# First products of a hidden block from 20 block products, in a kernel of linear attention and two feed-forward networks

### Which function is being tuned?

```python
def _attn_ref(q, k, v, beta):          # 4 x 8 heads, 768 steps, head size 48
    for t in range(S):
        y[:, :, t] = np.einsum('bhd,bhde->bhe', q[:, :, t], state)
        v_old = np.einsum('bhde,bhd->bhe', state, kt)
        state = state + bt[:, :, :, None] * np.einsum('bhd,bhe->bhde', kt, vt - v_old)

def _moe_ref(x, w_gate, w1, w2):       # 3072 tokens, 384 wide, 8 experts, 1024 hidden
    P = np.exp(logits)                 # logits = x @ w_gate, minus their maximum
    for _ in range(8):
        P /= P.sum(1, keepdims=True) + 1e-09
        P /= P.sum(0, keepdims=True) + 1e-09
        P *= N / E
    for e in range(E):
        h = np.maximum(x @ w1[e], 0.0)
        out += P[:, e:e + 1] * (h @ w2[e])

def _moe2_ref(x, w_in, w_out):         # 384 wide, 2048 hidden
    h = x @ w_in
    return (h * np.cos(h)) @ w_out
```

### What was edited?

For experts 1 to 7 the two slots of a unit become one scheme for the whole product of 4 x 3 weight blocks by 3 x 2 token blocks, in 19 steps of one block product and one of them of two (20 in place of 22). Its sums: 18 of weight blocks per unit (128x128, GpSimd), 13 of token blocks per pair of tiles (16 forms, VectorE), and on the results 9 copies out of PSUM (ScalarE) and 15 sums (VectorE) per unit. The eight cells of the result (hidden chunk by tile) go through a ring of four buffers into the second products, which lie as single thirds (three matmuls each) between the first products, 24 per unit. y stays in PSUM over both halves of an expert and is weighted and added once per expert. The weight blocks are loaded by four DMAs per unit. The 16 forms need 16 slots of high and low parts, so tiles of acc are stored to DRAM and brought back, the forms of the next pair are made ahead and partly kept in DRAM, and the second network takes its tiles in another order.

```diff
--- before.py
+++ after.py
...
 PAIRS = NT // 2
 UNITS = 2 * (N_EXP - 1)
 ALL_UNITS = PAIRS * UNITS
...
+ALL_EXPERTS = PAIRS * (N_EXP - 1)
+BLOCKS = 20
+F0, A42, F2, F3, F4, A22, F6, A41, A33, F8, F9, A32, F11, F12, F13, F14, A12, A13, A11, F18 = range(BLOCKS)
+A21, A23, A31, A43 = F2, F6, F9, F18
+RAW_GROUPS = ((A42, 2), (A22, 4), (F9, 2), (A12, 4))
+BLOCK_SUMS = 18
+UP_CHUNKS = BLOCKS * P // TILE
 DOWN_CHUNKS = CH * D_MODEL // TILE
...
+FORMS = 16
+X0, X1, X2, X3, X4, X5, X6, X12, X32, X8, X10, X11, X21, X14, X15, X18 = range(FORMS)
+E11, E21, E31, E12, E22, E32 = range(6)
+FORM_SUMS = 13
+PRODUCTS = (((F0, X0),), ((A42, X1),), ((F2, X2),), ((F3, X3),), ((F4, X4),), ((A22, X5),), ((F6, X6),),
+            ((A41, X12), (A33, X32)), ((F8, X8),), ((F9, X12),), ((A32, X10),), ((F11, X11),), ((F12, X32),),
+            ((F13, X21),), ((F14, X14),), ((A12, X15),), ((A13, X6),), ((A11, X2),), ((F18, X18),))
+ANEW = (0, 1, 3, 4, 7, 10, 12, 17)
+PARTS_UP = len(PRODUCTS)
+COPIES, SUMS, CELLS = 9, 15, 8
+COPIED_OF = {0: 1, 1: 2, 2: 3, 3: 4, 7: 5, 8: 6, 9: 7, 13: 8, 14: 9}
+SUMMED_OF = {4: 1, 5: 2, 6: 3, 10: 7, 11: 8, 12: 9, 15: 11, 16: 12, 17: 14, 18: 15}
+CELL_AT = ((1, 1), (2, 1), (3, 1), (1, 0), (0, 1), (0, 0), (2, 0), (3, 0))
+HI_OF = (1, 3, 4, 2, 5, 6, 7, 8)
+THIRDS = (1, 1, 1, 2, 1, 1, 1, 2, 1, 1, 1, 1, 2, 1, 1, 2, 1, 2, 1)
+SPARE = 6
+OWN = ((6, 7, 9, 8, 0, 1, 2, 3, 4, 5, 18, 10, 20, 11, 19, 21),)
+FREE = (tuple(range(12, 18)), OWN[0][10:])
+OWN += (FREE[0] + OWN[0][:10],)
+OWN += (FREE[1] + OWN[1][:10],)
+FIRST_ORDER = (X0, X1, X3, X4, X5, X6, X8, X10, X2, X12, X32, X11, X21, X14, X15, X18)
+EARLY_FORMS = 8
+LATER_ORDER = (X0, X1, X2, X6, X12, X8, X10, X11, X32, X21, X18, X14, X15)
+POOL_FORMS = (X3, X4, X5)
+LATE_FORMS = ((X6, X12, X8, X10, X11), (X18, X14, X15), (X21, X32))
+TILE_AT = (4, 5, 2, 3, 0, 1)
...
+    def expert_of(i, e):
+        return i * (N_EXP - 1) + e - 1
...
+    def block_of(t, buf, n):
+        return t[buf][:, n * P:(n + 1) * P]
...
+    def wait_cell_used(engine, x, half, c):
+        if half == 1 and c == 4:
+            engine.wait_ge(mo["y_out"], 6 * x + DC)
+        elif half == 1 and c == CELLS - 1:
+            engine.wait_ge(mo["y_out"], 6 * x + 2 * DC)
...
+            engine.wait_ge(mo["used"], 14 * x + 8 * half + c + 1 - (half == 1 and c > 4))
...
         def load_up(p, buf):
...
+            at = 0
+            for first, n in RAW_GROUPS:
+                sp.dma_start(uraw[buf][:, first * P:(first + n) * P], wcat[p, :, at:at + n * P]).then_inc(mo["up_loaded"], 16)
...
+        def unit(i, e, half):
+            u, x = unit_of(i, e, half), expert_of(i, e)
+            following, buf = 2 * e + half + 1, (u + 1) % 2
+            if following == PASSES1:
+                following = 2
+            opens, closes = e == 1, e == N_EXP - 1
+            if u > 0:
+                sp.wait_ge(mo["up_parts"], PARTS_UP * u)
+                if u + 1 < ALL_UNITS:
...
+        def wait_read(u, p):
+            if p in COPIED_OF:
+                pe.wait_ge(mo["copied"], COPIES * u + COPIED_OF[p])
+            else:
+                pe.wait_ge(mo["summed"], SUMS * u + SUMMED_OF[p])
...
+        def third(x, half, n, opening=False):
+            c, d = divmod(n, DC)
+            u = 2 * x + half
+            j, k = CELL_AT[c]
+            if d == 0:
+                pe.wait_ge(mo["cell_lo"], CELLS * u + c + 1)
+                if c < 2:
+                    pe.wait_ge(mo["down_lo"], DOWN_CHUNKS * u + c + 2)
+            first = half == 0 and c in (0, CH - 1)
+            last = half == 1 and c in (CH, CELLS - 1)
+            if first and opening:
+                pe.wait_ge(s["y_evac"], 6 + 2 * NT * DC)
+                if c == CH - 1:
+                    pe.wait_ge(s["pt_read"], 2)
+            elif first:
+                pe.wait_ge(mo["y_weighed"], 6 * (x - 1) + (0 if k == 1 else DC) + d + 1)
+            y = yps[k][d][:, :]
+            w_h = dhi[half][:, j * D_MODEL + d * P:j * D_MODEL + (d + 1) * P]
+            w_l = dlo[half][:, j * D_MODEL + d * P:j * D_MODEL + (d + 1) * P]
+            pe.matmul(y, w_h, hhi[:, c % CH, :], start=first, stop=False)
+            pe.matmul(y, w_h, hlo[:, c % CH, :], start=False, stop=False)
+            mm = pe.matmul(y, w_l, hhi[:, c % CH, :], start=False, stop=last)
+            if last:
+                mm.then_inc(mo["y_out"], 1)
+            elif d == DC - 1:
+                mm.then_inc(mo["used"], 1)
+        def unit(i, e, half, new_forms=False, opening=False, left=None):
+            u, x = unit_of(i, e, half), expert_of(i, e)
+            done, known = 0, []
+            for p in range(PARTS_UP):
+                bank = hps[(p + half) % 2]
+                if left is not None and p < 2:
+                    pe.wait_ge(s["h_split"], p + 1 + 2 * NT * CH)
+                elif p < 2:
+                    wait_read(u - 1, p + PARTS_UP - 2)
                 else:
...
+                    wait_read(u, p - 2)
+                for n, (w, k) in enumerate(PRODUCTS[p]):
+                    if w % CH == 0:
+                        pe.wait_ge(mo["up_lo"], UP_CHUNKS * u + w // CH + 1)
+                    if new_forms and k not in known:
+                        known.append(k)
+                        wait_form(i, k)
+                    x_h, x_l = form_hi(i, k), form_lo(i, k)
+                    w_h, w_l = block_of(uhi, half, w), block_of(ulo, half, w)
+                    pe.matmul(bank[:, :], w_h, x_h, start=p in ANEW and n == 0, stop=False, skip_group_check=True)
+                    pe.matmul(bank[:, :], w_h, x_l, start=False, stop=False, skip_group_check=True)
+                    mm = pe.matmul(bank[:, :], w_l, x_h, start=False, stop=True, skip_group_check=True)
+                mm.then_inc(mo["up_parts"], 1)
+                if left is not None and p < 3:
+                    left[p]()
+                for n in range(THIRDS[p]):
+                    if p >= 10:
+                        third(x, half, done - 3 * CH, opening)
+                    elif left is None:
+                        third(x if half else x - 1, 1 - half, 3 * CH + done, opening)
+                    done += 1
...
+        def keep(u, p, to, bank):
+            act.wait_ge(mo["up_parts"], PARTS_UP * u + p + 1)
+            act.activation(to, bank[:, :], ACT.Copy).then_inc(mo["copied"], 1)
+        def relu_of(u, x, half, c, count, opening=False):
+            act.wait_ge(mo["summed"], SUMS * u + count)
+            if opening and c < CH:
+                act.wait_ge(s["y_done"], 3 + 2 * NT * DC)
             else:
...
+                wait_ring(act, x, half, c)
+            act.activation(hhi[:, c % CH, :], cell_sum[c], ACT.Relu).then_inc(mo["cell_hi"], 1)
+        def unit(i, e, half, opening=False, after_switch=False, before_switch=False, ending=False, x2=False):
+            u, x = unit_of(i, e, half), expert_of(i, e)
+            banks = (hps[half], hps[1 - half])
+            if opening:
+                act.wait_ge(mo["x_chain"], FORM_SUMS)
+                act.wait_ge(s["h_split"], 2 + 2 * NT * CH)
+            else:
+                act.wait_ge(mo["cell_lo"], CELLS * u - 3)
+            keep(u, 0, t22, banks[0])
+            keep(u, 1, t42, banks[1])
+            if not opening:
+                act.wait_ge(mo["cell_lo"], CELLS * u)
+            keep(u, 2, t41, banks[0])
+            if after_switch:
+                late_hi(i, X32, 2)
+                late_hi(i, X21, 2)
+            keep(u, 3, t21, banks[1])
+            if not opening:
                 for chunk in range(DOWN_CHUNKS):
                     down_hi(u, half, chunk)
...
+            if after_switch:
+                late_hi(i, X18, 1)
+                late_hi(i, X14, 1)
+                late_hi(i, X15, 1)
+            if before_switch:
+                act.wait_ge(mo["x_chain"], FORM_SUMS * (i + 2))
+                for k in range(SPARE):
+                    split_form(i + 1, k)
+            if x2:
+                for t in range(2):
+                    x2_hi(t)
+            keep(u, 7, c7, banks[1])
+            keep(u, 8, t31, banks[0])
+            relu_of(u, x, half, 0, 4, opening)
+            keep(u, 9, t32, banks[1])
+            relu_of(u, x, half, 3, 6, opening)
+            relu_of(u, x, half, 1, 7, opening)
+            if not ending:
+                for chunk in range(4):
                     up_hi(u + 1, 1 - half, chunk)
...
+            act.wait_ge(mo["cell_lo"], CELLS * u + 2)
+            keep(u, 13, t11, banks[1])
+            relu_of(u, x, half, 2, 10, opening)
+            keep(u, 14, t12, banks[0])
+            if not ending:
+                up_hi(u + 1, 1 - half, 4)
+            else:
+                for chunk in range(NT // 2):
+                    split_hi(0, chunk, STAGED, 0)
+            if before_switch:
+                for k in LATE_FORMS[0]:
+                    late_hi(i + 1, k, 0)
+            relu_of(u, x, half, 4, 11)
+            relu_of(u, x, half, 5, 13)
```

(267 more changed lines are left out.)

501 lines of the change are left out of this document (257 added, 244 removed).

### What did one profiled run look like?

One profiled execution on the slowest core, in us unless ns is written; L12 is line 12 of the kernel. 1 busy time (PEld: TensorE's weight loads), 2 busy tenths in 40 slices (PEclk: granted clock), 3 DMA queues, 4 the chain that ended last, 5 costly groups with the idle time before them and its releaser, 6 DMA issues.

```text
span 2185.0 us, 40999 instructions
## 1 busy us (share of the span) xinstructions
PE 2121.3 (97%) x15633; PEld 1750.0 (80%) x15633; DVE 1275.0 (58%) x1992; ACT 1004.3 (46%) x1712; POOL 1084.7 (50%) x878
## 2 busy tenths in 40 slices
PE   7888999999999999999999999999999999999999
PEld 6767778878888888788888887888888878888887
DVE  8888825455444454564445444544544458777777
ACT  4555443234434343353434343444434447666665
POOL 1000010457877787787778778877877750000000
PEclk7699999999999999999999999999999999999999
DMA  5434434132112221321222122122211210000001
GB/s 142 112 86 107 119 95 161 66 94 65 55 45 67 61 59 53 106 53 44 67 60 60 53 67 60 51 64 67 53 55 65 53 58 15 15 14 15 0 15 72
DMA packets 72280, 140.35 MB, mean 64 GB/s; under 512 B 7264, under 2 KB 47520, under 8 KB 72160
## 3 DMA queue, kind: packets, MB, share of 16 engines
q1 hardware_dynamic: 72160, 138.65, 22.5%
HBM read 120.43 MB, written 13.47 MB: 61 GB/s over the span
## 4 chain that ended last, share of the span: by engine, by line
PE 89%; DVE 7%; issue 2%; ACT 1%; DMA 1%; SPq 0%; DVEq 0%; ACTq 0%
PE h L968 5%; PE h L969 5%; PE h L970 5%; PE p_h L968 4%; PE p_h L969 4%; PE p_h L970 4%; PE cy_y_y L1032 3%; PE cy_y_y L1031 3%; PE cy_y_y L1033 3%; PE am_y L1032 3%; PE am_y L1033 3%; PE am_y L1031 3%; PE h L887 2%; PE h L888 2%; PE h L889 2%; PE p_h L887 2%
## 5 line engine op out<-in xcount | busy, mean ns | idle before, releaser
L1659 POOL TENSOR_TENSOR acc<-acc,py 128x512 f32<-128x512 f32 x252 | 338.3, 1370 | 44.2 <-DVE py L2082 43.0
L1479 ACT ACTIVATE hhi<-sums 128x512 fp32r<-128x512 f32 x252 | 159.1, 632 | 372.1 <-PE cy_y_y L1033 180.4
L1648 POOL TENSOR_TENSOR ulo<-uraw,uhi 128x512 fp32r<-128x512 f32 x210 | 310.4, 1507 | 6.9 <-ACT uhi L1436 6.9
L2071 DVE SCALAR_TENSOR_TENSOR hlo<-sums,hhi 128x512 fp32r<-128x512 f32 x252 | 241.8, 960 | 114.1 <-ACT hhi L1479 114.1
L1479 ACT ACTIVATE hhi<-h 128x512 fp32r<-128x512 f32 x84 | 50.4, 600 | 401.6 <-PE h L970 401.6
L1626 POOL TENSOR_TENSOR wlo<-stage,whi (+1 forms) x30 | 38.5, 1296 | 358.3 <-ACT whi L1279 352.9
L2071 DVE SCALAR_TENSOR_TENSOR hlo<-h,hhi 128x512 fp32r<-128x512 f32 x84 | 58.0, 691 | 265.4 <-ACT hhi L1479 265.4
L968 PE MATMUL h<-xhi,uhi 128*128 128x512 f32 x504 | 197.2, 391 | 6.6 <-DVE hlo L2071 5.7
L970 PE MATMUL h<-xhi,ulo 128*128 128x512 f32 x504 | 196.6, 390 | 0.0
L969 PE MATMUL h<-xlo,uhi 128*128 128x512 f32 x504 | 196.6, 390 | 0.0
L1676 POOL TENSOR_TENSOR uraw<-uraw 128x256 f32<-128x256 f32 x42 | 31.9, 759 | 322.2 <-DMA uraw<-wcat 322.2
(11 more groups left out here) (345 smaller groups left out, 5441.9 us busy)
## 6 DMA issues: line engine op xcount, KB each, us to landing
uraw<-wcat SPq DMA_DIRECT2D x42, 768.0 KB, 4.3
draw<-wcat SPq DMA_DIRECT2D x42, 768.0 KB, 4.3
pb<-p_scratch SPq DMA_DIRECT2D x48, 256.0 KB, 6.6
kq<-kqt SPq DMA_DIRECT2D x48, 192.0 KB, 3.5
stage<-wcat SPq DMA_DIRECT2D x10, 768.0 KB, 4.5
v<-vrow SPq DMA_DIRECT2D x24, 192.0 KB, 4.0
kb<-krow SPq DMA_DIRECT2D x24, 192.0 KB, 3.8
acc<-yT SPq DMA_DIRECT2D x144, 32.0 KB, 2.4
```

The costliest lines, as they stand in the source:

```text
L1479: act.activation(hhi[:, cell, :], came, ACT.Relu).then_inc(mo[name], 1)
L1648: pool.tensor_tensor(ulo[buf][:, c], uraw[buf][:, c], uhi[buf][:, c].bitcast(F32), ALU.subtract).then_inc(mo["up_lo"], 1)
L1659: pool.tensor_tensor(y, y, py[:, d, :], ALU.add).then_inc(mo["y_added"], 1)
L2071: dve.scalar_tensor_tensor(out=hlo[:, cell, :], in0=came, scalar=0.0, in1=hhi[:, cell, :].bitcast(F32), op0=ALU.max, op1=ALU.subtract).the ...
```

### How fast was the old version?

| | |
|---|---|
| median of the timed runs | 2181.84 us |
| the profiled execution's own time | 2187.01 us |
| span of its trace | 2185.0 us |
| TensorE matmul (PE) busy | 2121.3 us, 97%, 15,633 matmuls |
| VectorE (DVE) | 1275.0 us, 58% |
| ScalarE (ACT) | 1004.3 us, 46% |
| GpSimd (POOL) | 1084.7 us, 50% |
| chain that ended last | PE 89%, DVE 7%, issue 2%, ACT 1%, DMA 1% |

### What did the forecast say?

TensorE's matmuls were taken to bound the kernel where the change acts. 2182 - 57 (matmuls) + 15 (waiting) + 10 (switches of pairs, start, second network's first tiles) = 2150 us; predicted 2149 us, range 2126 to 2174.

### What happened to the run time?

The edit cost 3.8% of the run time.

The changed kernel takes 2265.57 us, the median of four runs (2259.56 to 2268.73), against 2181.30 us for the kernel before: a ratio of 1.0383, 95% interval 1.0360 to 1.0406. It is 84 us slower, where 33 us of gain were forecast.

The account below looks back on a forecast made before the run.

Parts of the forecast that it names:

- Fewer matmuls: First products on TensorE: 20 x 3 matmuls per unit in place of 22 x 3, removing 252 on the end-setting chain, 57 us.
- The GpSimd chain: In each unit: load, sums and two low parts end 16 to 17 us in, TensorE arrives at 16.3; 15 us waiting overall.
- VectorE was taken as free: From 1400 to 1700 us: VectorE counted as busy only 146 us, against TensorE's 300.00 us.
- The changes of pair: Two switches load VectorE and ScalarE with 13 sums and 16 splits each: 10 us, with start and second network's first tiles.
- The way to a slower kernel: GpSimd's chain ends 1.6 us late in each unit, giving back 67 us, ending at 2202 us; slower given 0.09.

### Why was the prediction wrong?

Faster by 33 us was forecast (2149 us, range 2126 to 2174); the kernel became 84 us slower (2265.57 us). **The main cause is VectorE's in-order run of operations with both operands in SBUF, which GpSimd's work beside them stretches from 0.69 to as much as 1.78 us.** They stand between the eighth step of the first products and the first second products of the same unit, and TensorE waits for the low part at their end. With four of these sums made on 8 columns the kernel took 2203.39 us, 62 us less, and a unit away from the changes of pair (an ordinary unit) 30.50 us in place of 32.05. With VectorE left alone and GpSimd's weight sums cut to 8 columns it took 2208.61 us, and in units where GpSimd was then idle the very same VectorE operations took 0.69 us.

- **Fewer matmuls: right.** That 252 matmuls go, at 0.2264 us each, held. A unit needs 29.88 us on TensorE in place of 31.28 us, and 29.92 us was measured for the shortest units once the four sums were short. 57 us were there to be had.
- **The GpSimd chain: right in size, wrong as the last wait.** The prediction added up load, 18 weight sums and two low parts, and put 15 us of waiting on it. The load did land 4.9 us after its issue, and the sums took 8.1 us (1632.1 to 1640.2). In all 27 ordinary units the two low parts were done 0.3 to 1.2 us before TensorE was ready for the first second product of the unit's own cells, and 0.7 to 2.5 us before it started. What released it was VectorE's low part, 0.1 to 0.3 us after its end. Of the 15 us of waiting nothing came about in ordinary units. GpSimd was last only around the changes of pair and at the two ends of the stretch.
- **The step that failed: VectorE was taken as free.** It was counted by its busy share and never followed as a chain. Behind the eighth step come ScalarE's copy (0.60 us), two SBUF sums and a low part: 5.8 us from 1606.24 to 1612.07, against the 4.6 us that TensorE took from there. The three took 5.1 us; in a unit of the run with short weight sums, with GpSimd idle, the same three took 3.2 us, ScalarE's high part between them included. TensorE stood 1.0 us on the mean (0.4 to 1.6) at the first second product of an ordinary unit, and 1.0 us more at the fourth in every first half. At the fourth it waits for the seventh VectorE operation of this run, a low part that took 1.58 us beside GpSimd in first halves; in second halves, where GpSimd was idle at that place, it took 0.69 us and TensorE did not stand. The prediction had read that VectorE stretches GpSimd's sums (1.19 us in place of 0.74); the VectorE operation beside it had itself taken 0.89 us, against 0.69 with a PSUM operand, and that side was not used. The page before has it as well: low parts with two SBUF operands 0.96 us on the mean, with one in PSUM 0.69 us.
- **The changes of pair: under-sized.** 10 us were allowed for them, with the start and the second network's first tiles. The three units behind the weighing of expert 0 (one for each pair of tiles) lose 34.0 us against 29.88 us each: the DMA queue stands 5 us at a wait ahead of the raw load, the load lands 8 us after its issue, TensorE waits 8.45 us in one piece, and in that pause the granted clock falls to 0.50, its 1.2 GHz level, so that the next matmuls run 0.43 us apart. With only the order of the queue changed the kernel took 2253.60 us, 12 us less. The eight other units around the two changes of pair lose 43.9 us together. In them VectorE makes the forms in between: 5 low parts of forms stand in its queue at 908.8 us for 6.2 us, and TensorE waits 4.6 us for the sum behind them. No run cut these forms out; this part is read from the trace alone.
- **Sum.** For the 38 units between the fourth and the last raw load the traces show 1201.3 us before and 1266.8 us after. Fewer matmuls give -53.2 us (38 x 1.40). The 27 ordinary units give back 58.6 us (27 x 2.17); the stalls at the first and fourth second product are 1.45 us of the 2.17, and smaller stalls at the seventh, with about 0.1 us at the matmuls behind each stall, are most of the rest. The other eleven wait 72.8 us (the 34.0 and 43.9 us above, less 5.1 us that fall ahead of the late fourth load), where they lost 12.6 us before. That makes +65.6 us. The stretch ahead of the fourth load adds 7.4 us, and the two traced spans lie 72.8 us apart. The rest of the 84 us is a matter of which executions were traced: the one after was the fastest of four (2259.56 us), and the one before, at 2187.01 us, was slower than the median of that kernel (2181.30 us). The first units' own loss was not taken apart.
- **The way to a slower kernel** that the prediction named ended at the right place (the first second product of a unit) but on the wrong engine.

The Trainium skill, SBUF — State Buffer, section "Who interferes with whom", states that a VectorE instruction with two SBUF inputs contends with a GpSimd instruction that reads SBUF, and that one with at most one SBUF input, outside the 2-port perf modes, does not. The traces here agree: 1.72 to 1.78 us beside GpSimd and 0.68 to 0.69 us without it for two SBUF inputs, and 0.67 to 0.69 us throughout for the 462 sums with a PSUM operand.

### What carries over to other kernels?

A scheme with fewer products buys its gain with sums, and each sum belongs to a chain from one product to the next: follow that chain on every engine at the new pace of TensorE, not the engine's busy share (VectorE was busy 72% of the time and yet late). Price an operation with both operands in SBUF as it runs beside the other engine's work, here up to 1.78 us and not 0.69, and read such a contention in both directions. Where VectorE is behind for a whole stretch, exchanging two of its operations moves the stall and can lengthen it (here 13 us slower); shortening the work in the stretch removed most of the stalls. Moving work out of the stretch was not tried.

### What did the runs show of the hardware that was not expected?

- While both engines work on SBUF operands they advance in step: VectorE starts an operation every 1.69 us (1608.61, 1610.31, 1611.99) and GpSimd needs 4.67 us for three, where alone they take 0.69 and 1.27 us. From start to start, which is the fair measure, the pace alone is 0.61 us (1593.79 to 1594.40, in the run with short weight sums) and 1.26 us (three in 3.79 us there), so 1.87 us of work takes 1.69 us.
- Beside GpSimd a short operation stays long: VectorE's four SBUF-only sums, made on 8 columns in place of 512, still took 0.63 us and 0.88 us on the mean in 600 to 900 us. Over that whole run they took 0.15 to 0.17 us where GpSimd was idle, and 0.69 us on the mean where it was busy.

```profile
L2355 DVE TENSOR_TENSOR sums<-sums,kept 128x8 f32<-128x8 f32 x19 | 12.0, 633 | 14.2 <-ACT kept L1632 13.9
...
L2355 DVE TENSOR_TENSOR kept<-kept,sums 128x8 f32<-128x8 f32 x9 | 7.9, 881 | 0.0
```
